# Listing the tokens of the first eight slots ahead of the others, and moving the gate arithmetic behind the first split

**Profiler page.** The page is one execution under the profiler, slowest core; times in us unless marked ns, Lnnn a source line. Parts: engine busy times, 40 slices in busy tenths (PEclk is TensorE's granted clock), DMA queues, the critical chain, the costliest instruction groups (busy, mean ns, idle before and its releaser), DMA issues.

```text
span 1381.3 us, 20500 instructions
## 1 busy us (share of the span) xinstructions
PE 1326.6 (96%) x6726; PEld 1092.9 (79%) x6727; DVE 544.5 (39%) x995; ACT 301.2 (22%) x623; POOL 418.2 (30%) x337
## 2 busy tenths in 40 slices
PE   7884999999999999979999999999999999999998
PEld 5663888888888888857888888888888888888887
DVE  6887122222222221244444444434444344444343
ACT  5672222122221221231121111211212112121111
POOL 3331764774883426765020020200201102001010
PEclk9996999999999999989999999999999999999999
DMA  7991778633553324441010010100100101001000
GB/s 266 328 325 43 254 223 272 191 97 125 181 182 116 106 99 139 154 155 62 1 61 0 1 61 0 50 11 0 61 0 24 37 0 61 0 0 46 1 31 16
DMA packets 59918, 130.52 MB, mean 94 GB/s; under 512 B 10640, under 2 KB 18896, under 8 KB 59888
## 3 DMA queue, kind: packets, MB, share of 16 engines
q1 hardware_dynamic: 36176, 72.33, 15.3%
q0 software_dynamic: 12000, 36.55, 8.5%
q10 hardware_dynamic: 11712, 21.24, 5.0%
HBM read 91.24 MB, written 38.85 MB: 94 GB/s over the span
## 4 chain that ended last, share of the span: by engine, by line
PE 91%; DMA 4%; DVE 3%; issue 1%; ACT 1%; SPq 0%; DVEq 0%; ACTq 0%
PE PS L838 27%; PE PS L848 27%; PE PS L715 15%; PE PS L746 15%; DMA work<-in_x_reads 4%; PE PS L739 3%; PE PS L703 1%; PE PS L819 1%; PE PS L592 1%; PE PS L550 1%; DVE work L1137 0%; DVE work L1276 0%; DMA work<-x_rows,slot_token 0%; DVE operands L1318 0%; PE PS L603 0%
## 5 line engine op out<-in xcount | busy, mean ns | idle before, releaser
L848 PE MATMUL PS<-weights,operands 128*128 128x512 f32 x1632 | 395.8, 390 | 1.4 <-DVE work L1347 1.2
L838 PE MATMUL PS<-operands,weights 128*128 128x512 f32 (+1 forms) x1728 | 395.7, 379 | 0.0
L838 PEld LDWEIGHTS PS<-operands,weights 128*128 128x128 f32 x1728 | 315.0, 189 | 61.8
L848 PEld LDWEIGHTS PS<-weights,operands 128*128 128x128 f32 x1632 | 304.0, 188 | 64.0 <-DVE work L1347 1.6
L516 POOL DMA_INDIRECT out<-work,sorted_words x32 | 31.4, 982 | 626.7 <-ACT work L1048 619.4
L1345 DVE TENSOR_SCALAR work<-PS 128x512 f32<-128x512 f32 (+1 forms) x144 | 95.3, 662 | 310.2 <-PE PS L838 310.2
L1042 ACT ACTIVATE operands<-work 128x512 fp32r<-128x512 f32 (+1 forms) x144 | 87.7, 609 | 590.4 <-DVE work L1347 590.4
L715 PE MATMUL PS<-weights,operands 128*128 x888 | 212.3, 395 | 1.1 <-DVE operands L1307 1.1
L746 PE MATMUL PS<-weights,operands 128*128 x888 | 212.1, 394 | 0.8 <-DVE operands L1318 0.8
L715 PEld LDWEIGHTS PS<-weights,operands 128*128 128x128 f32 x888 | 164.0, 188 | 34.9 <-issue 1.4
L746 PEld LDWEIGHTS PS<-weights,operands 128*128 128x128 f32 x888 | 164.0, 188 | 34.4 <-issue 1.1
(11 more groups left out here) (174 smaller groups left out, 793.9 us busy)
## 6 DMA issues: line engine op xcount, KB each, us to landing
raw_weights<-in_w SPq DMA_DIRECT2D x24, 512.0 KB, 3.5
work<-in_w SPq DMA_DIRECT2D x24, 512.0 KB, 3.5
y_slots<-work ACTq DMA_DIRECT2D x41, 256.0 KB, 2.2
x_slots<-work SPq DMA_DIRECT2D x39, 256.0 KB, 4.0
work<-x_slots ACTq DMA_DIRECT2D x39, 256.0 KB, 2.7
work<-in_x_reads SPq DMA_DIRECT2D x16, 577.0 KB, 6.5
work<-in_x_scores SPq DMA_DIRECT2D x16, 576.0 KB, 5.6
raw_weights<-in_w POOLq DMA_DIRECT2D x16, 512.0 KB, 4.8
```

The lines of the kernel that those rows point to most:

```text
L838: mm = pe.matmul(PS[:, up_bank(s, f), 0:n], W[:, c0:c0 + P], y[k][:, 0:n], start=(k == 0 and y is yTh and w == W1H), stop=(k == KD - 1 and ...
L848: return pe.matmul(PS[:, 4 + t, :], g[f % 2][:, t * P:(t + 1) * P], W[:, c0:c0 + DM], start=(f == 0 and g is gh and w == W2H), stop=(f == ...
```

**Starting point.**

| | before |
|---|---|
| median of 3 runs | 1383.95 us (1382.6 to 1386.74) |
| profiled execution | 1383.01 us |
| its span | 1381.3 us |
| PE busy | 1326.6 us (96%) |
| DVE / ACT / POOL busy | 544.5 / 301.2 / 418.2 us |
| chain that ended last, by engine | PE 91%, DMA 4%, DVE 3%, issue 1%, ACT 1% |

**Computes.**

```python
def _moe_ref(x, expert_emb, tau, w1, w2) -> np.ndarray:
    ...
    logits = xn @ en.T / tau
    expert_idx = np.argmax(logits, axis=1)
    ...
    gate_w = probs[np.arange(N), expert_idx]
    out = np.zeros((N, D), dtype=np.float32)
    for e in range(E):
        mask = expert_idx == e
        ...
        h = np.maximum(x[mask] @ w1[e], 0.0)
        out[mask] = gate_w[mask, None] * (h @ w2[e])
    return out.astype(np.float32)

def _moe2_ref(x, w_in, w_out) -> np.ndarray:
    h = x @ w_in
    relu6 = np.clip(h + 3.0, 0.0, 6.0)
    g = h * relu6 / 6.0
    return (g @ w_out).astype(np.float32)
```

**Change tried.**

- The slots are parted in the first 8 (`SOON`) and the other 33 (`LATER`). Slot equality, the products with tile number and token number, the pick and the final list are made per part. The first part's list is made before the second part's pick, and the gather of slot 8 waits for the second list.
- The areas of the routing's tensors are laid out anew; `r_B` lies where attention's results lay, and VectorE waits for the stores of those results before it writes there.
- The expert one-hot is written in the order of its storage (expert, then tile), with its inputs read across; before, it was written across.
- The gate's reciprocal and the sorted positions (`gates`) stand behind the split of slot 0. The counts that they need are copied out of PSUM first.
- In slot 0, TensorE's waits for its operands stand inside both branches of the conditional rather than ahead of it. The second half of slot 0's ReLU goes from ScalarE to VectorE.
- The spare matmuls go from 18, 8 and 16 to 8, 8 and 4.

```diff
@@ -59,6 +59,8 @@
 LAST = SLOT_TILES - 1
+SOON = 8
+LATER = SLOT_TILES - SOON
 
@@ -145,28 +147,34 @@
         r = Area()
-        r_B = r(TILES, P, dt=BF16)
-        r_xT = r_B.rearrange("p t c -> p (t c)").bitcast(F32)[:, 0:2 * DM].rearrange("p (n c) -> p n c", c=P)
-        r_sq = r_B.rearrange("p t c -> p (t c)").bitcast(F32)[:, 2 * DM:3 * DM]
-        r_A = r(TILES, 2, SLOT_TILES, dt=BF16)
-        r_eq = r(TILES, SLOT_TILES, dt=BF16)
-        r_tmp8 = r(SLOT_TILES, E)
-        r_te = r(SLOT_TILES)
+        r_xT = r(2 * KD, P)
+        r_sq = r(DM)
+        r_A = [r(TILES, 2, SOON, dt=BF16)]
+        r_eq = [r(TILES, SOON, dt=BF16)]
         r_d = r(TILES, E)
...
         r_first = r(TILES, E)
+        r.at = 6 * DM
+        r_eq.append(r(TILES, LATER, dt=BF16))
+        r.at = 8 * DM
+        r_tmp8 = r(SLOT_TILES, E)
+        r_te = r(SLOT_TILES)
         r_rank = r(TILES, E)
+        r_A.append(r(TILES, 2, LATER, dt=BF16))
+        r_small = r(8, TILES)
         r_oh = r(E, TILES, dt=BF16)
...
         r_upto = r(E, TILES, dt=BF16)
-        r_small = r(8, TILES)
-        r_nt = r(6, E)
+        r_nt = r(7, E)
         r_nti = r(2, E, dt=I32)
...
         assert r.at <= results_at, (r.at, results_at)
+        r.at = results_at
+        r_B = r(TILES, P, dt=BF16)
+        slots_of = (slice(0, SOON), slice(SOON, SLOT_TILES))
 
@@ -468,6 +477,8 @@
                 first = 0 if j % 4 >= 2 else 1
+                if j == SOON:
+                    pool.wait_ge(tokens_listed, 2)
                 if j // 4 > first:
@@ -680,13 +691,19 @@
 
-            pe.wait_ge(scaled_made, 1)
-            for i in range(TILES):
-                if i % (TILES // 2) == 0:
-                    pe.wait_ge(b_made, 2 * i // TILES + 1)
-                mm = pe.matmul(PS[:, 4, 0:2 * SLOT_TILES], r_B[:, i], r_A[:, i].rearrange("p a c -> p (a c)"),
-                               start=(i == 0), stop=(i == TILES - 1))
-            mm.then_inc(picked, 1)
+            def pick(part):
+
+                slots = slots_of[part]
+                pe.wait_ge(scaled_made, part + 1)
+                pe.wait_ge(numbered, part + 1)
+                for i in range(TILES):
+                    if i % (TILES // 2) == 0:
+                        pe.wait_ge(b_made, 2 * i // TILES + 1)
+                    mm = pe.matmul(PS[:, 4, 2 * slots.start:2 * slots.stop], r_B[:, i],
+                                   r_A[part][:, i].rearrange("p a c -> p (a c)"), start=(i == 0), stop=(i == TILES - 1))
+                mm.then_inc(picked, 1)
+
+            pick(0)
 
@@ -718,21 +735,30 @@
                          for n in range(2)]
-                pe.wait_ge(xth_made, j + 1)
-                pe.wait_ge(xtl_made, j + 1)
-                wait_count(pe, relu_done, 2 * j)
+                def operands_ready():
+                    pe.wait_ge(xth_made, j + 1)
+                    pe.wait_ge(xtl_made, j + 1)
+                    wait_count(pe, relu_done, 2 * j)
+
+                within = isinstance(j, int) and j == 0
+                if not within:
+                    operands_ready()
                 with pe.If(need < E * CHUNKS):
+                    if within:
+                        operands_ready()
                     for i, term in enumerate(terms):
...
                 with pe.Else():
+                    if within:
+                        operands_ready()
                     unused().then_inc(pe_m1, 1)
...
                 for n in range(2):
-                    pe.wait_ge(relu_done, 2 * j + n + 1)
+                    pe.wait_ge(relu_done, 2 if isinstance(j, int) and j == 0 else 2 * j + n + 1)
                     wait_count(pe, htl_made, 2 * j - 1 + n)
@@ -767,14 +793,15 @@
 
-            spare(18)
+            spare(8)
+            pick(1)
             pe.wait_ge(tables_made, 2)
...
             turn_hidden(0)
-            spare(16)
+            spare(4)
             first_products(1)
@@ -958,8 +985,9 @@
             act.activation(r_e, r_d, ACT.Exp).then_inc(lg_exp, 1)
-            act.wait_ge(eq_made, 1)
-            act.activation(r_A[:, :, 1], r_eq, ACT.Copy, scale=token_p[:, 0:1]).then_inc(scaled_made, 1)
+            for part in range(2):
+                act.wait_ge(eq_made, part + 1)
+                act.activation(r_A[part][:, :, 1], r_eq[part], ACT.Copy, scale=token_p[:, 0:1]).then_inc(scaled_made, 1)
 
@@ -973,7 +1001,7 @@
                 wait_count(act, pe_t2, 2 * j)
-                for n in range(2):
+                for n in range(1 if isinstance(j, int) and j == 0 else 2):
                     act.activation(hid[:, n * 512:(n + 1) * 512], PS[:, 1 + n, :], ACT.Relu).then_inc(relu_done, 1)
@@ -1240,7 +1268,8 @@
             step(dve.tensor_reduce(r_small[:, 5], r_first, AX.X, ALU.max))
-            dve.tensor_tensor(r_oh_bf, r_first, r_small[:, 5].unsqueeze(2).to_broadcast((P, TILES, E)), ALU.is_equal)\
+            dve.tensor_tensor(r_oh, r_first.rearrange("p t e -> p e t"),
+                              r_small[:, 5].unsqueeze(1).to_broadcast((P, E, TILES)), ALU.is_equal)\
                 .then_inc(onehot_made, 1)
@@ -1265,21 +1294,39 @@
             step(dve.tensor_copy(r_pos_bf, r_posi))
-            shape = (P, TILES, SLOT_TILES)
-            step(dve.tensor_tensor(r_eq, iota_tile[:].unsqueeze(1).to_broadcast(shape),
-                                   r_pos_bf[:, 0].unsqueeze(2).to_broadcast(shape), ALU.is_equal))
-            dve.sem_inc(eq_made, 1)
-            step(dve.tensor_tensor(r_A[:, :, 0], r_eq, iota_tile[:, 0:TILES].unsqueeze(2).to_broadcast(shape), ALU.mult))
+
+            def slot_equals(part):
+                numbers = iota_tile[:, slots_of[part]]
+                shape = (P, TILES, numbers.shape[1])
+                step(dve.tensor_tensor(r_eq[part], numbers.unsqueeze(1).to_broadcast(shape),
+                                       r_pos_bf[:, 0].unsqueeze(2).to_broadcast(shape), ALU.is_equal))
+                dve.sem_inc(eq_made, 1)
+
+            def slot_numbers(part):
+                shape = (P, TILES, r_eq[part].shape[2])
+                dve.tensor_tensor(r_A[part][:, :, 0], r_eq[part], iota_tile[:, 0:TILES].unsqueeze(2).to_broadcast(shape),
+                                  ALU.mult).then_inc(numbered, 1)
+
+            def list_tokens(part):
+                slots = slots_of[part]
+                dve.wait_ge(picked, part + 1)
+                step(dve.tensor_copy(r_inv[:, :, slots], PS[:, 4, 2 * slots.start:2 * slots.stop].rearrange("p (a c) -> p a c", a=2)))
+                dve.scalar_tensor_tensor(out=slot_token[:, slots], in0=r_inv[:, 0, slots], scalar=float(P),
+                                         in1=r_inv[:, 1, slots], op0=ALU.mult, op1=ALU.add).then_inc(tokens_listed, 1)
+
+            slot_equals(0)
+            slot_numbers(0)
+            for q in range(QUADS):
+                dve.wait_ge(x_stored[q], 16 * B)
             shape = (P, TILES // 2, P)
...
                     .then_inc(b_made, 1)
-            dve.wait_ge(picked, 1)
-            step(dve.tensor_copy(r_inv, PS[:, 4, 0:2 * SLOT_TILES].rearrange("p (a c) -> p a c", a=2)))
-            dve.scalar_tensor_tensor(out=slot_token[:], in0=r_inv[:, 0], scalar=float(P), in1=r_inv[:, 1],
-                                     op0=ALU.mult, op1=ALU.add).then_inc(tokens_listed, 1)
+            slot_equals(1)
+            list_tokens(0)
+            slot_numbers(1)
 
@@ -1289,17 +1336,8 @@
 
-            step(dve.tensor_scalar(r_small[:, 7], r_small[:, 6], 1e-9, None, ALU.add))
-            step(dve.reciprocal(gate, r_small[:, 7]))
-            counts = PS[:, 2, E:2 * E]
-            step(dve.tensor_tensor(r_cum, upto_e[:], counts.unsqueeze(1).to_broadcast((P, E, E)), ALU.mult))
-            step(dve.tensor_reduce(r_nt[:, 3], r_cum, AX.X, ALU.add))
-            step(dve.tensor_tensor(r_nt[:, 4], r_nt[:, 3], counts, ALU.subtract))
-            step(dve.tensor_tensor(r_nt[:, 5], r_nt[:, 1], r_nt[:, 4], ALU.subtract))
-            step(dve.tensor_tensor(r_rank, r_oh_bf, r_nt[:, 5].unsqueeze(1).to_broadcast((P, TILES, E)), ALU.mult))
-            step(dve.tensor_reduce(r_small[:, 6], r_rank, AX.X, ALU.add))
-            dve.tensor_tensor(sorted_at[:], r_small[:, 5], r_small[:, 6], ALU.subtract).then_inc(tokens_sorted, 1)
-
+            dve.tensor_copy(r_nt[:, 6], PS[:, 2, E:2 * E])
+            list_tokens(1)
 
@@ -1376,7 +1414,23 @@
 
+            def gates():
+
+                step(dve.tensor_scalar(r_small[:, 7], r_small[:, 6], 1e-9, None, ALU.add))
+                step(dve.reciprocal(gate, r_small[:, 7]))
+                counts = r_nt[:, 6]
+                step(dve.tensor_tensor(r_cum, upto_e[:], counts.unsqueeze(1).to_broadcast((P, E, E)), ALU.mult))
+                step(dve.tensor_reduce(r_nt[:, 3], r_cum, AX.X, ALU.add))
+                step(dve.tensor_tensor(r_nt[:, 4], r_nt[:, 3], counts, ALU.subtract))
+                step(dve.tensor_tensor(r_nt[:, 5], r_nt[:, 1], r_nt[:, 4], ALU.subtract))
```

(8 more changed lines are left out.)

**Estimate beforehand.** A serial routing chain ending in slot 0's gather was taken to set when TensorE starts the expert products. Gains 3.2 - 0.1 + 0.5 + 1.0 = 4.6 us, less 0.5 us for the clock, gave 1379.8 us, range 1377.8 to 1382.8.

**Effect.** About level: a run takes 0.23% less time than it did.

The changed kernel takes 1380.83 us against 1384.49 us (medians of 20 runs each). The ratio measured over these runs is 0.9977, 95% interval 0.9967 to 0.9986, so 3.2 us less (1.9 to 4.6); the two medians by themselves lie 3.7 us apart. One of the 20 executions of the kernel before took 4714.7 us, which moves its median by only 0.06 us. The profiled execution took 1381.69 us, its span is 1379.9 us (1381.3 us before).

What follows compares the result with a forecast made beforehand.

Steps and rivals of the forecast that it cites:

- The shorter list: Routing chain on VectorE: one-hot in storage order 0.8 us less, slot equality and tile-number product for 8 slots 2.3 us less.
- The second part's slot equality runs beside the pick's end: Routing chain before slot 0's gather: the later slots' equality overlaps the end of the pick; no separate cost given.
- Starts and lands about 3.2 us earlier: Slot 0's gather: both its start and its landing, 3.56 us to landing, come about 3.2 us earlier.
- The second pick's matmuls: During slot 0's gather: the second pick ends almost together with the gather and costs 0.1 us.
- The branch ahead of the wait: Between slot 0's split and first product: taking the branch before the wait removes 0.5 us of 0.60 us issue.
- Slot 1: Before slot 1's products: with 4 spares and shared ReLU, VectorE's half and its split set the time; 1.0 us goes.
- The gates: Gate work moved behind slot 0's split: falls into the time of slot 0's products and costs nothing.
- The clock: TensorE in slot 0: fewer spare matmuls and an earlier start may leave part at half clock; 0.5 us taken off.
- The strongest way to the other side: Slots 0 and 1: clock stays down or falls again, taking back 6 us: 1385.5 us; no chance of its own given.

Runs made afterwards that it cites:

- the repetition: The changed kernel run again with no edit, beside the other follow-up kernels: 1380.9 us, ratio to the kernel before 0.9987 [0.9977, 0.9997].

**Why the prediction was right in its time and half wrong in its sum.**

The prediction said 1379.8 us (1377.8 to 1382.8), 4.6 us of gain on the path less 0.5 us for the clock. It measured 1380.83 us, 3.2 us less than before (1.9 to 4.6). The profiles show 1.9 to 2.1 us of that, and the main cause is that the routing chain on VectorE reaches slot 0's gather 3.29 us sooner and that slot 1 waits about 1 us less. More wasn't gained because slot 0's rows land 0.7 us later after the gather's start and because TensorE does slot 0 at half clock, which costs 1.5 to 1.8 us. Lengths are counted from VectorE's first step on the row norms, which the change leaves alone ("the norms").

- **The shorter list was right.** Expected were 0.8 us from the one-hot and 2.3 us from slot equality and numbers. Measured: 1.32 to 0.64 us, which is 0.68 us; from the first slot operation to the place one-hot 3.40 us before and 0.94 us after, which is 2.46 us; 0.16 us between the place one-hot's end and the gather. The gather starts 3.29 us sooner, 3.2 us expected.
- **"The second part's slot equality runs beside the pick's end" held only in part.** It takes 1.32 us and ends at 130.18 us, the pick's last matmuls at 129.62 us, and VectorE copies the pick's sums at 130.34 us. So the slot equality, and no longer the pick, releases the first list, later by some 0.6 us (an estimate, as the ends of matmuls are modelled). No run puts it behind the first list.
- **"Starts and lands about 3.2 us earlier" failed in "lands".** The landing takes 4.28 and 4.31 us in two profiles of the changed kernel, 3.54 to 3.58 us in three kernels with one list. 0.63 us of that is GpSimd's issue: 1.88 against 1.25 us. With VectorE's 1.32 us product of the second part moved behind the expert table, that issue took 1.26 us and the landing 3.7 us, and the next issue, which then overlapped it, took 1.70 us. The change puts a long VectorE operation beside the very issue it hastens. The Trainium skill, "SBUF — State Buffer", section "SBUF: two separate sides", says that the descriptors of a transfer from GpSimd's queue are made on GpSimd, and that VectorE and GpSimd contend for a shared pair of ports when VectorE has two inputs in SBUF and GpSimd reads SBUF. By that rule the trace agrees: the product has two inputs there, and its overlap of 0.96 us with the issue (130.99 to 131.95) goes with an issue that much longer than the usual 0.95 us. That the issue reads SBUF at that moment is shown by no row.
- **The second pick's matmuls cost nothing by themselves** (0.1 us expected): they end at 134.08 us, 1.2 us ahead of the landing. The second list's price came through the longer issue and the clock.
- **The branch ahead of the wait was mis-sized**: 0.5 us expected, 0.17 us seen where the clock was up, 0.60 us before against 0.43 us.
- **Slot 1 was right in size**: from the end of slot 0's products to slot 1's first product 147.87 - 144.55 = 3.32 us before and 147.76 - 145.40 = 2.36 us after, 0.96 us; 1.0 us expected. VectorE's half of the ReLU is on the path as said, its split isn't: the split ends at 147.23 us, and the four spares that are left hold the products until 147.70 us.
- **The gates cost nothing**, as said: VectorE does them from 137.77 to 140.63 us and has nothing more to do for slot 0 until 145.42 us.
- **The clock was named, and set off at 0.5 us; it cost 1.5 to 1.8 us.** This is the term of the sum that was off most. From the landing to the end of slot 0's products the changed kernel takes 10.12 and 9.84 us in two profiles, and 8.33 us with three more spares behind the first pick and six behind the second, which brought the clock to 1.00. With one list, 8 spare matmuls rather than 18 lengthened the stretch from the norms to slot 1's first product from 33.16 to 35.00 us: the transposes from 0.64 to 1.09 us, the 8 spares behind them to 1.9 us, so that they and not the split held the products up, and the products from 5.75 to 7.11 us. In the changed kernel the products took 7.10 and 6.82 us, the first 2.9 and 2.3 us of them at half clock. The prediction saw that fewer spares and an earlier start both worked against the clock, but it priced them as a chance and not as the usual case. In the kernel before 18 spares followed the pick at once; the clock rose while they ran and held through the 1.52 us pause ahead of the transposes. In the changed kernel the 8 spares are over at 131.35 us with the clock still at 0.50, and 0.71 us and 1.32 us without work lie round the second pick. Where the work lies counts, and not only its amount: with the second part's product moved, and no spare more, the second pick ran into the transposes without a pause and the clock was up when slot 0's products began. That is one profile, and no run has more spares with the pauses left.

The sum by these numbers: 3.29 - 0.72 + 0.17 + 0.96 - 1.84 = 1.86 us, against 1.89 and 2.12 us in two profiles (40.83 less 38.94 and 38.71, from the norms to the end of slot 1's products). The terms are the gather's start, its landing, the branch, slot 1, and the clock's price as the two kernels with one list show it. The rest of the run carries it through: from the end of slot 1's products to the last instruction it is 1227.7 us before and 1226.4 and 1227.6 us after. The time measured over 20 runs, 3.2 us, contains the 1.9 to 2.1 us only near the lower end of its interval (1.9 to 4.6), and the repetition came to 1.8 us (0.4 to 3.2). Whether there is another 1 us outside the routing I can't tell; no profile shows it. So the forecast time came as near as it did partly by luck: on the path the change gave half of the 4.1 us forecast.

The strongest way to the other side (the clock stays down into slots 0 and 1, 6 us lost) came in part: it stayed down in slot 0 alone.

The parting of the list and the cut of the spares, both in this change, nearly cancel. The parting brings the gather 2.47 us sooner, but the landing takes 0.7 us more and the clock 1.5 to 1.8 us: with the old single list and 18 spares the rest of the change gave the same stretch to the end of slot 1's products, 38.90 us against 38.94 and 38.71 us. The parting pays once the clock is up for slot 0's products: 37.91 us with the nine further spares, 37.56 us with the second part's product moved behind the expert table. In total time these two runs, at 1381.92 and 1380.4 us, can't be told from the changed kernel.

**What to carry to other kernels.**

Matmuls that only fill time are part of the critical path's budget: whoever shortens the path ahead of them should read the granted clock where the real work starts, before and after. What counts is that the clock rises ahead of that work, and not too long ahead. It needn't be fed up to the last moment: in the kernel before it held through a last pause of 1.52 us. But 30 matmuls ahead of a wait of several us brought it up and lost it again. When a transfer issued by GpSimd is hastened, look at what VectorE does in that very microsecond.

**What the runs showed that I had not expected.**

- The clock rose, with 30 dense matmuls, to a mean of 0.66 over 116.0 to 121.2 us, stayed at 1.00 through 4.8 us with only 0.98 us of busy time, and was at 0.56 and then 0.50 in the 6.2 us after that, though 16 and 34 matmuls ran there. The Trainium skill, "TensorE: Matmul & The Clock Gate", section "What's actually happening", names two rates, 1.2 and 2.4 GHz, set by how busy TensorE has been; all windows here that lie on one side of a change read 0.50 or 1.00, so the trace agrees.
- An indirect gather's issue of 0.95 us stretched to 1.88 us beside one VectorE operation of 1.32 us with two bf16 inputs, and to 1.25 us beside one of 0.50 us. In three issues the added time is near the overlap with the two-input operation that was running when the issue began: 0.93 us for 0.96 us (changed kernel), 0.30 us for 0.33 us (kernel before), 0.75 us for 0.82 us (the second issue with the product moved). A fourth fits less well, 0.23 us for 0.41 us (the third issue before). In the changed kernel a two-input operation of 0.50 us that began at 132.07 us, inside the issue, added nothing.
- A VectorE operation on 272 elements that writes bf16 across a stride took 1.32 us; the same with a dense output and its f32 input read across took 0.64 us.
- Slot 0's rows landed 4.28, 4.31, 4.47 and 5.04 us after the issue began in four profiles of three kernels where that issue took 1.88 us each time; the spread of 0.76 us is unexplained.
